# Another order of the attention prologue in a fused attention and two-layer-MLP kernel

**Profile.** The page is one execution under the profiler, slowest core; times in us unless marked ns, Lnnn a source line. Parts: engine busy times, 40 slices in busy tenths (PEclk is TensorE's granted clock), DMA queues, the critical chain, the costliest instruction groups (busy, mean ns, idle before and its releaser), DMA issues.

```text
span 926.8 us, 14324 instructions
## 1 busy us (share of the span) xinstructions
PE 905.2 (98%) x5774; PEld 760.8 (82%) x5774; DVE 449.4 (48%) x614; ACT 301.0 (32%) x561; POOL 293.8 (32%) x267
## 2 busy tenths in 40 slices
PE   8889989999999999999999999999999999999998
PEld 8888978887887888788888888888888888888886
DVE  6885755555655555555335543333333333333332
ACT  3532322223232322332245443232332332332322
POOL 3422222222222222222234334234243343343322
PEclk9999999999999999999999999999999999999999
DMA  9421211211111111110213200010100100100101
GB/s 293 145 68 50 78 40 40 67 39 40 49 40 39 40 39 43 47 57 1 69 35 96 75 1 1 1 35 0 35 1 1 35 0 1 35 1 1 34 1 35
DMA packets 31987, 39.47 MB, mean 43 GB/s; under 512 B 2097, under 2 KB 25137, under 8 KB 31921
## 3 DMA queue, kind: packets, MB, share of 16 engines
q1 hardware_dynamic: 31920, 38.55, 13.7%
HBM read 33.82 MB, written 4.72 MB: 42 GB/s over the span
## 4 chain that ended last, share of the span: by engine, by line
PE 88%; DVE 5%; issue 1%; ACT 1%; DVEq 0%
PE y_ps L727 13%; PE y_ps L729 13%; PE y_ps L728 13%; PE h_ps L727 10%; PE h_ps L729 9%; PE h_ps L728 9%; PE a_ps L728 3%; PE a_ps L727 3%; PE a_ps L729 3%; PE a_ps L668 2%; PE a_ps L690 2%; DVE prod L514 2%; PE a_ps L685 2%; PE t_ps L728 1%; PE t_ps L727 1%; PE t_ps L729 1%
## 5 line engine op out<-in xcount | busy, mean ns | idle before, releaser
L352 POOL TENSOR_TENSOR g_lo<-g,g_hi 128x512 fp32r<-128x512 f32 (+1 forms) x208 | 255.8, 1230 | 585.4 <-ACT g_hi L439 585.3
L727 PE MATMUL y_ps<-g_lo,w_hi 128*128 128x512 f32 (+1 forms) x624 | 233.6, 374 | 1.1 <-POOL g_lo L352 0.9
L729 PE MATMUL y_ps<-g_hi,w_lo 128*128 128x512 f32 (+1 forms) x624 | 232.9, 373 | 0.0
L728 PE MATMUL y_ps<-g_hi,w_hi 128*128 128x512 f32 (+1 forms) x624 | 232.8, 373 | 0.0
L432 ACT ACTIVATE g<-h_ps 128x512 f32<-128x512 f32 (+1 forms) x151 | 83.5, 553 | 338.7 <-PE h_ps L729 332.9
L727 PE MATMUL h_ps<-x_lo,w_hi 128*128 128x512 f32 (+1 forms) x453 | 174.7, 386 | 11.8 <-DVE x_lo L566 10.1
L579 DVE SCALAR_TENSOR_TENSOR g<-g 128x512 f32<-128x512 f32 x96 | 66.4, 692 | 227.6 <-ACT g L432 227.6
L729 PE MATMUL h_ps<-x_hi,w_lo 128*128 128x512 f32 (+1 forms) x453 | 167.5, 370 | 0.0
L728 PE MATMUL h_ps<-x_hi,w_hi 128*128 128x512 f32 (+1 forms) x453 | 167.2, 369 | 0.0
L727 PEld LDWEIGHTS y_ps<-g_lo,w_hi 128*128 128x128 f32 x624 | 117.9, 189 | 22.9 <-issue 1.4
L728 PEld LDWEIGHTS y_ps<-g_hi,w_hi 128*128 128x128 f32 x624 | 117.9, 189 | 20.7
(11 more groups left out here) (85 smaller groups left out, 835.1 us busy)
## 6 DMA issues: line engine op xcount, KB each, us to landing
qk_sb<-qk SPq DMA_DIRECT2D x24, 448.0 KB, 3.9
y_all<-w SPq DMA_DIRECT2D x16, 384.0 KB, 8.3
alpha_sb<-decays SPq DMA_DIRECT2D x24, 224.0 KB, 3.1
v_sb<-v SPq DMA_DIRECT2D x24, 192.0 KB, 3.8
y<-y_all SPq DMA_DIRECT2D x18, 256.0 KB, 2.5
qk_sb<-w SPq DMA_DIRECT2D x8, 384.0 KB, 3.2
alpha_sb<-w SPq DMA_DIRECT2D x4, 384.0 KB, 2.9
att<-w SPq DMA_DIRECT2D x4, 384.0 KB, 2.9
```

The costliest lines, as they stand in the source:

```text
L352: nc.gpsimd.tensor_tensor(g_lo[:, s % G_RING, 0:w_], g32[:, s % G32_RING, 0:w_], g_hi[:, s % G_RING, 0:w_].bitcast(F32), ALU.subtract).the ...
L727: nc.tensor.matmul(out_, wh, lo, start=start, stop=False)
L728: nc.tensor.matmul(out_, wh, hi, start=False, stop=False)
L729: last = nc.tensor.matmul(out_, wl, hi, start=False, stop=stop)
```

**Starting point.**

| | before |
|---|---|
| time, median of 3 runs | 929.42 us (929.38 to 929.43) |
| the profiled execution's span | 926.8 us |
| PE busy | 905.2 us, 98% |
| DVE busy | 449.4 us, 48% |
| ACT busy | 301.0 us, 32% |
| POOL busy | 293.8 us, 32% |
| chain of work that ended last: PE | 88% of the span |
| PE idle before the y_ps products of L727 (624 of them), all together | 1.1 us |
| PE idle before the h_ps products of L727 (453 of them), all together | 11.8 us |

**Task.**

```python
# q, k, v, alpha: (4, 8, 768, 48)
for t in range(S):
    state = alpha[:, :, t, :, None] * state + einsum('bhd,bhe->bhde', k[:, :, t], v[:, :, t])
    y[:, :, t] = einsum('bhd,bhde->bhe', q[:, :, t], state)
x = y as (3072, 384)
h = x @ w_in;   x = (max(h, 0) + alpha1 * min(h, 0)) @ w_out      # d_ff 2048
h = x @ w2_in;  x = g(h) @ w2_out    # g: h above 1, 0 below -1, (h + 1)^2 / 4 between
```

**Change tried.** TensorE's order becomes scores 0, scores 1, outputs 0, sums 0, outputs 1, turn 0, sums 1, turn 1 ("mix" is split in its two halves). Of the idle products 5 stand behind scores 0 instead of 12, 4 behind turn 1 instead of 2, and the others go. The 24 at the start stay. Unit 1's outputs are copied to the part of `y_all` that the first block's result fills much later, so that they need not wait for the turn of unit 0. ScalarE copies both outputs before it rounds `x_hi` of unit 0, and splits weight tile 2 ahead of them instead of behind.

```diff
@@ -47,9 +47,9 @@
         for _stage, _lag in (("decay", 5), ("scores", 2), ("mix", 1), ("turn", 0)):
             PLAN.setdefault(_turn - _lag, []).append((_stage, _u))
 ORDER = ("turn", "scores", "mix", "decay")
-FIRST_PLAN = [("scores", 0), ("scores", 1), ("mix", 0), ("turn", 0), ("mix", 1), ("turn", 1)]
+FIRST_PLAN = [("scores", 0), ("scores", 1), ("outputs", 0), ("sums", 0), ("outputs", 1), ("turn", 0), ("sums", 1), ("turn", 1)]
 WARM = 24
-FILL = {("scores", 0): 12, ("scores", 1): 1, ("mix", 0): 1, ("turn", 0): 1, ("mix", 1): 2, ("turn", 1): 2}
+FILL = {("scores", 0): 5, ("turn", 1): 4}
 
 
 def plan_of(step):
@@ -111,7 +111,7 @@
         p_last = sb("p_last", [P, 2, PAIRS])
         k_tok = sb("k_tok", [P, PAIRS, ROWS])
         att = sb("att", [P, 2, PAIRS, CHUNK])
-        o_tok = sb("o_tok", [P, HEADS, HD])
+        o_tok = sb("o_tok", [P, D_MODEL])
         state = sb("state", [P, 2, PAIRS, 2 * HD])
         causal = sb("causal", [P, 1, CHUNK])
         ident = sb("ident", [P, P])
@@ -238,6 +238,9 @@
         def turn_bank(u):
             return y_ps[2] if u == 1 else t_ps
 
+        def out_tok(u):
+            return y_all[:, 0].rearrange("p m t -> p (m t)") if u == 1 else o_tok[:]
+
         def att_of(u):
             return g32[:].rearrange("p e (h t) -> p e h t", h=PAIRS) if u == 1 else att[:]
 
@@ -402,8 +405,9 @@
 
             def copy_outputs(u):
                 act.wait_ge(outputs_done, u + 1)
-                ge(act, o_turned, u)
-                nc.scalar.activation(o_tok[:].rearrange("p h d -> p (h d)"), scores_bank(u, 0)[:, 0:D_MODEL],
+                if u > 1:
+                    act.wait_ge(o_turned, u)
+                nc.scalar.activation(out_tok(u), scores_bank(u, 0)[:, 0:D_MODEL],
                                      ACT.Copy).then_inc(o_tok_done, 1)
 
             def turn_hi(u):
@@ -456,11 +460,11 @@
             copy_k(0)
             split_w(0)
             split_w(1)
+            split_w(2)
             copy_outputs(0)
             copy_k(1)
+            copy_outputs(1)
             turn_hi(0)
-            copy_outputs(1)
-            split_w(2)
             turn_hi(1)
             split_w(3)
             split_w(4)
@@ -670,8 +674,8 @@
                         if h == PAIRS - 1:
                             last.then_inc(scores_done, 1)
 
-            def mix(u):
-                q, vs, o, sums = qk_of(u)[0:ROWS, 0], v_of(u), scores_bank(u, 0), scores_bank(u, 1)
+            def outputs(u):
+                q, vs, o = qk_of(u)[0:ROWS, 0], v_of(u), scores_bank(u, 0)
                 pe.wait_ge(v_loaded[u % 2], 16 * load_count(u))
                 for e in range(2):
                     pe.wait_ge(masked, 2 * u + e + 1)
@@ -690,6 +694,9 @@
                             last = nc.tensor.matmul(o[t, c], att_of(u)[:, e, h, t], vs[:, c], start=fresh(u),
                                                     stop=fresh(u) or e == 1)
                 last.then_inc(outputs_done, 1)
+
+            def sums_of(u):
+                vs, sums = v_of(u), scores_bank(u, 1)
                 if keeps_state(u):
                     pe.wait_ge(k_tok_done, states_before(u) + 1)
                     for h in range(PAIRS):
@@ -704,7 +711,7 @@
                     pe.wait_ge(k_tok_done, states_before(u) + 1)
                 elif u >= 2:
                     pe.wait_ge(x_lo_done, u)
-                o = o_tok[:].rearrange("p h d -> p (h d)")
+                o = out_tok(u)
                 for m in range(KT):
                     last = nc.tensor.transpose(turn_bank(u)[:, m * P:(m + 1) * P], o[:, m * P:(m + 1) * P], ident[:])
                 last.then_inc(o_turned, 1)
@@ -712,8 +719,10 @@
             def attention(stage, u):
                 if stage == "scores":
                     scores(u)
-                if stage == "mix":
-                    mix(u)
+                if stage in ("mix", "outputs"):
+                    outputs(u)
+                if stage in ("mix", "sums"):
+                    sums_of(u)
                 if stage == "turn":
                     turn_outputs(u)
 
```

**Predicted.** The prediction took TensorE to bound the kernel, busy for 98% of the span, so a prologue shorter by 2.6 us comes off the end: 929.4 minus 2.6 is 926.8 us, 8 times in 10 between 924.8 and 928.8.

**Effect.** Run time stayed within half a per cent, down by 0.25%.

| | before | after |
|---|---|---|
| time, median of 13 runs | 929.47 us (926.48 to 929.93) | 927.26 us (924.77 to 928.38) |
| ratio after to before | | 0.9975 (95% interval 0.9968 to 0.9983) |
| the profiled execution's span | 926.8 us | 924.8 us |
| PE busy | 905.2 us | 902.9 us |
| mean granted clock of the profiled execution | 0.996 | 0.995 |

The kernel is 2.2 us (0.25%) faster; 926.8 us was forecast, with a range of 924.8 to 928.8. The span, from the first to the last instruction, shrank by more: its median is 924.7 us over the 13 executions of the kernel after, against 927.8 over 33 of the kernel before. The time less the span was 1.7 to 1.8 us in each of those 33 executions, but 2.0 to 3.1 us (mean 2.4) in the 13. The runs do not say why, so a comparison of medians alone can be off by some 0.7 us.

The account below looks back on a forecast made before the run.

Parts of the forecast that it names:

- TensorE bounds the kernel behind the prologue, so the prologue's gain reaches the end: Whole kernel: TensorE is busy for 98% of the span, so what the prologue gives up in length comes off the end.
- Fewer idle products bring unit 1's mask 1.2 us forward: Prologue: with 5 idle products TensorE is free at about 11.8 us; unit 1's mask starts at about 13.8, 1.2 us earlier.
- The new order brings about as much again: Prologue: sums, turn and idle products no longer stand ahead of outputs 1, which start at about 15.3 us instead of 17.75.
- Outputs of unit 1 start 2.45 us earlier and x_lo of unit 1 ends 2.6 us earlier, at 18.7: End of prologue: outputs 1 start at about 15.3 us; copy, turn 1, x_hi and x_lo follow at their old lengths.
- Weight tile 2, now ahead of both copies on ScalarE, should have landed by 14 us: Prologue, ScalarE: weight tile 2 should have landed by about 14 us, now that it stands ahead of both copies.
- The risk: one more fall of the clock in the two later stretches, at 1.8 us each: Two later 20 us stretches at clock 0.91: one fall more gives 928.6 us, one fewer 925.0.
- The risk that fewer idle products lose the clock in the prologue: Prologue: with fewer idle products TensorE could lose its clock, costing as much as a later fall, about 1.8 us.

Follow-up runs that it names:

- the version with 5: Kernel after with turn 1 ahead of sums 1, first activation and g_hi ahead of weight splits, 9 idle products ahead of blocks 1 and 2: 922.54 us.

**Why the prediction was right.**

**The main cause.** The first product of the MLP waits for the turned outputs of unit 1, and behind it TensorE is busy nearly all the time. In the profiles that product started at 21.48 us before and 19.29 after, 2.2 us earlier. With TensorE's clock held at its upper level by idle products in both kernels, the lead was 2.23 us at the first step of the MLPs and still 2.23 us at the last. The measured gain of the change is 2.2 us, from 929.47 to 927.26. That it equals the lead is partly luck. The span, from the first instruction to the last, shrank by 3.1 us (medians of 927.8 and 924.7); 0.3 us of that came at the very end, where the last output landed sooner, and some 0.5 us is not located. The time outside the span rose by 0.7 us. The forecast had none of these, and none is explained.

**TensorE bounds the kernel behind the prologue, so the prologue's gain reaches the end.** Right. With the clock's falls prevented in both kernels the change was worth 2.8 us (926.10 to 923.29), of which the profiles show 2.23 us as the prologue's lead, kept to the end, and 0.3 us behind TensorE's last product; the rest is not located.

**Fewer idle products bring unit 1's mask 1.2 us forward.** Right. With only this made (5 instead of 12 behind the first scores) the profile's way from the first decay scan to the first output product of the MLP was 1.21 us shorter, and the span times the mean granted clock, averaged over the executions (which takes out most of what falls of the clock cost), 1.2 us.

**The new order brings about as much again.** Right. With 12 idle products kept and all else changed, span times clock was 1.3 us under the kernel before. By the median times alone each half gave as much as the whole (2.5 and 2.4 us, against 2.2 for both together), so the division rests on the profiles and on span times clock.

**Outputs of unit 1 start 2.45 us earlier and x_lo of unit 1 ends 2.6 us earlier, at 18.7.** A little too much: 2.31 us, and 19.15 us instead of 18.7, 2.18 earlier. Two things account for it. The first decays landed 0.23 us later in the profile of after than in that of before. And the forecast had the later steps follow at their old lengths and sums 1 and turn 0 fit into ScalarE's copy. They do not: the copy ended at 17.10, but TensorE, with sums 1 ahead, reached the turn of unit 1 only at 17.48. With turn 1 put ahead of sums 1 that same stretch, from the first scan to the first output product, was 0.30 us shorter.

**Weight tile 2, now ahead of both copies on ScalarE, should have landed by 14 us.** Right; the split there began at 12.69. That it stands there matters little: put back behind the copies it cost 0.1 us.

**The risk: one more fall of the clock in the two later stretches, at 1.8 us each.** The price was a little high: both falls prevented gave 3.2 us of span in the kernel after (4.0 us of median time, 0.6 of it outside the span) and 3.0 us in the kernel before, so 1.5 to 1.6 us each. The cause was missing. The falls follow a wait of TensorE of 2.73 us ahead of blocks 1 and 2, which the change does not touch; they come in some executions and not in others, in both kernels. That is most of the scatter of 924.77 to 928.38 us. In both profiles the stretches of 60 to 80 and 120 to 140 us have a clock of 0.91. In stretches of 1 us the falls began about 1 us earlier after than before (at 69 to 70 us instead of 70 to 71, and at 127 to 128 instead of 128 to 129), while the waits had moved by 2.1 us. So the second fall began within the wait before and behind its end after, and 0.3 us of the lead was lost there. The forecast's risk, that a shifted schedule meets the clock otherwise, was thus real, but small.

**The risk that fewer idle products lose the clock in the prologue.** None of the 13 executions of the changed kernel shows it (mean clocks of 0.994 to 0.998, as with falls at the long waits), though the granted clock of the profile can't witness for the prologue. But without any idle product behind a stage two executions of twelve had a mean clock of 0.990 and took 930 us, and with 1 instead of 5 (and 22 instead of 24 at the start) three of five had 0.998 or less where the version with 5 had 0.999 or 1.000. That the low clock of these lay in the prologue is a guess.

**What to carry to other kernels.**

Where one engine bounds the whole kernel, its start is a chain of its own: follow it from the load to the first main product, and let nothing stand ahead of a step of it that the step does not need, filler included. Filler that keeps the clock has two sides: put ahead of a wait that is longer than it, it is free and here saved some 3 us; put ahead of work that may be ready, it costs what it outlasts. When a kernel's runs scatter by more than the change is worth, look for a wait behind which the clock falls in some of them; filling it gives both a faster kernel and a sharper measurement (here a scatter of 0.6 and 1.4 us instead of 3.6 and 3.5). And look at the span beside the time: here they moved by different amounts, 3.1 and 2.2 us.

**What was not expected of the hardware.**

- A wait of TensorE of 2.73 us brought the granted clock from 1.00 to 0.50 (1.2 instead of 2.4 GHz) for more than 3 us in some executions and not in others (16 of 20 such waits in ten profiles); the three waits of 1.54 us ahead of the later blocks brought it down in neither of the two profiles of before and after. With 2.2 us of each long wait filled by idle products, all seventeen executions of three kernels had clocks of 0.999 or 1.000; a fourth, which also had fewer idle products in the prologue, did not keep them. The Trainium skill, "TensorE: Matmul & The Clock Gate", Part 1 ("The HAM clock gate"), says that the window in which the gate watches the engine is "free-running" and "doesn't reset when your kernel starts"; that agrees with the scatter of the falls, and no run here shows the cause itself.
- The same 24 idle products at the very start took 6.97 to 8.43 us in twelve profiles that had them. In the profile of after the first 14 of their 48 matmuls started 0.21 us apart and the rest 0.11; in the slowest of the twelve it was the first 26. So the clock came up at different times. How much a filler behind them costs depends on that.
- From 2 to 16 us of the kernel without any idle product the profile gives a granted clock of 1.00 while matmuls took up to 1.8 times as long (2.08 against 1.16 us for 16 scores).
- The time of an execution less its span was 1.7 to 1.9 us in every execution of nine kernels of the study. In the other five it was 2.3 to 2.5 us on average, with single values from 1.8 to 3.1, though they differ from the nine by a few instructions only. What decides it is open.
